# Key transposes ahead of the whole product, and the gate columns' product with w_out turned round

**Profile.** How to read it: one execution, slowest core, us unless ns; L and a number is a source line. 1 busy time by engine, 2 the same in 40 slices (tenths; PEclk the granted TensorE clock), 3 DMA queues, 4 the chain that set the end, 5 groups by cost and what they waited for, 6 DMA issues and landing times.

```text
span 914.3 us, 29619 instructions
## 1 busy us (share of the span) xinstructions
PE 841.5 (92%) x12005; PEld 693.1 (76%) x12006; DVE 489.4 (54%) x882; ACT 341.0 (37%) x628; POOL 327.1 (36%) x373
## 2 busy tenths in 40 slices
PE   4999889999999999999999999982699999999995
PEld 3665557788778877877788788881588999989985
DVE  2577657766676677667767732425473333333331
ACT  1444444444644454445535522311442222122220
POOL 6344445454434443444344203902032222222211
PEclk9999988999999999999999999995799999999998
DMA  7434211111121112111211110006501111111111
GB/s 257 131 106 137 84 53 45 41 41 40 40 75 41 40 40 74 41 41 40 75 32 31 26 56 17 35 16 254 215 29 45 44 34 43 41 43 40 37 44 30
DMA packets 44634, 58.35 MB, mean 64 GB/s; under 512 B 8424, under 2 KB 36856, under 8 KB 43616
## 3 DMA queue, kind: packets, MB, share of 16 engines
q1 hardware_dynamic: 40992, 46.15, 16.8%
q0 software_dynamic: 3520, 10.44, 3.7%
HBM read 42.41 MB, written 9.84 MB: 57 GB/s over the span
## 4 chain that ended last, share of the span: by engine, by line
PE 43%; DVE 3%; DMA 2%; issue 2%; POOL 1%; ACT 1%; DVEq 0%; POOLq 0%; ACTq 0%
PE banks L1662 12%; PE banks L1676 11%; PE banks L1515 8%; PE banks L1533 5%; PE banks L1693 2%; DMA xs<-kept_rows,index_now 1%; PE banks L1642 1%; ACT experts L854 1%; PE banks L1453 1%; DVE xr L1005 0%; PE banks L1465 0%; PE banks L1443 0%; DMA out<-ys,index_now 0%; PE banks L1371 0%; PE banks L1325 0%
## 5 line engine op out<-in xcount | busy, mean ns | idle before, releaser
L1515 PE MATMUL banks<-xr,w12r 128*128 128x512 f32 x864 | 222.6, 404 | 0.6 <-DVE xr L1005 0.5
L1515 PEld LDWEIGHTS banks<-xr,w12r 128*128 128x128 f32 x864 | 156.2, 189 | 37.2 <-DVE xr L1005 2.5
L1662 PE MATMUL banks<-experts,kept 128*128 x486 | 123.7, 409 | 8.9 <-DVE experts L1256 8.1
L1676 PE MATMUL banks<-experts,kept 128*128 x624 | 115.1, 340 | 0.0
L1662 PEld LDWEIGHTS banks<-experts,kept 128*128 128x128 f32 x486 | 92.2, 194 | 30.0 <-issue 9.6
L1533 PE MATMUL banks<-kept,hr 128*128 128x392 f32 x576 | 112.1, 346 | 0.0
L1676 PEld LDWEIGHTS banks<-experts,kept 128*128 128x128 f32 x624 | 107.3, 188 | 0.0
L566 POOL TENSOR_TENSOR kb<-keys,beta_sb 128x384 f32<-128x384 f32 x24 | 29.1, 1214 | 210.5 <-PE banks L1475 210.5
L1533 PEld LDWEIGHTS banks<-kept,hr 128*128 128x128 f32 x576 | 100.7, 188 | 2.0
L697 ACT ACTIVATE inv<-banks 128x512 f16<-128x512 f32 x96 | 57.1, 595 | 62.8 <-PE banks L1371 62.3
L931 DVE TENSOR_TENSOR picked<-inv,masks_sb 128x512 f16<-128x512 f16 x96 | 48.5, 505 | 50.4 <-ACT inv L697 49.9
(11 more groups left out here) (160 smaller groups left out, 1296.8 us busy)
## 6 DMA issues: line engine op xcount, KB each, us to landing
raw<-in_moe_w SPq DMA_DIRECT2D x6, 1536.0 KB, 7.6
kq<-in_qT SPq DMA_DIRECT2D x24, 256.0 KB, 2.7
vals<-in_v SPq DMA_DIRECT2D x25, 192.0 KB, 3.3
kept_rows<-rows SPq DMA_DIRECT2D x6, 770.0 KB, 4.8
kraw<-in_k SPq DMA_DIRECT2D x24, 192.0 KB, 2.5
w3T<-in_w3T SPq DMA_DIRECT2D x8, 512.0 KB, 4.7
w<-in_w SPq DMA_DIRECT2D x8, 384.0 KB, 3.9
xT<-yT SPq DMA_DIRECT2D x48, 64.0 KB, 2.3
```

Of the source, the lines that this page charges most:

```text
L1515: last = mm(psum[:, UP + w, :], w12r[:, p, w, k, j * P:(j + 1) * P], xr[:, r, k, :], start=(k == 0 and p == r), stop=(k == KT - 1 and p == 1))
L1662: last = mm(psum[:, f, :], xsr[:, w, p, k, :], experts[:, bass.ds(slot * (2 * WE) + at, FF // 2)], start=(k == 0 and p == r), stop=(k == K ...
L1676: last = mm(psum[:, 4 + w, 0:DM], hTr[:, p, k, :], experts[:, bass.ds(slot * (2 * WE) + at, DM)], start=(k == 0 and p == r), stop=(k == FT ...
```

**Starting point.**

| | before |
|---|---|
| median of 3 runs | 916.21 us |
| profiled execution, its own time | 916.15 us |
| span in the profile | 914.3 us |
| mean granted TensorE clock | 0.971 |
| TensorE products busy | 841.5 us (92%) |
| VectorE, ScalarE, GpSimd busy | 489.4, 341.0, 327.1 us |
| gate columns (L1494), busy | 11.1 us, 48 instructions |
| folds (L1485), busy | 54.1 us, 128 instructions |
| key transposes (L1311), busy | 16.9 us, 96 instructions |
| first unit's key transposes, keys ready at | 9.6 us |

**Computes.**

```python
# B, H, S, D = 4, 8, 768, 48: delta-rule attention
k_n = k / (np.linalg.norm(k, axis=-1, keepdims=True) + 1e-06)
for t in range(S):
    y[:, :, t] = np.einsum('bhd,bhde->bhe', q[:, :, t], state)
    v_old = np.einsum('bhde,bhd->bhe', state, kt)
    state = state + bt[:, :, :, None] * np.einsum('bhd,bhe->bhde', kt, vt - v_old)
# 3072 tokens of width 384: gated layer, d_ff 1024
x = (((x @ w1) * (x @ w2)) @ w3) @ w_out
# 8 experts, the best one for each token
logits = x @ w_gate + modality_bias[modality_id]
e_idx = np.argmax(logits, axis=1)
probs = softmax(logits)
out[mask_e] = gate_w * (np.maximum(x[mask_e] @ w1[e], 0.0) @ w2[e])
```

**Change tried.** In every turn the transposes of the next unit's keys come right behind the second dense piece and ahead of the whole product; ScalarE's copies change places in the same way. In turn 0 the gate columns are computed transposed: `wg` (8 columns) is the stationary side and `woT` moves in halves of 512 columns, so there are 6 products, none in the first place, and 1, 2, 1 and 2 in the next four. ScalarE copies each half of the 8 x 1024 result to SBUF (`wgo`, in the unused `xT`), and in the sixth place TensorE turns it back with 8 transposes.

```diff
+        wgo = xT[0:E, 0:2, :].rearrange("p k n -> p (k n)")
...
         def gates_of(u, at):
-            return range(4 * at, 4 * at + 4) if u == 0 else range(0)
+            return {1: (0,), 2: (1, 2), 3: (3,), 4: (4, 5)}.get(at, ()) if u == 0 else ()
...
# ScalarE
+            def take_gate_rows(half):
+                act.wait_ge(q["wgo_done"], half + 1)
+                nc.scalar.activation(wgo[:, half * FF // 2:(half + 1) * FF // 2], psum[0:E, UP + half, :], ACT.Copy
+                                     ).then_inc(q["wgo_rows"], 1)
...
             def dense(u, at):
+                if u == 0 and at in (2, 4):
+                    take_gate_rows(at // 2 - 1)
...
                 dense(u, 1)
+                if live(u + 1):
+                    take_kT(u + 1)
                 if live(u - 1):
                     take_whole_x(u - 1)
-                if live(u + 1):
-                    take_kT(u + 1)
                 if live(u):
                     take_right(u, 1)
...
# VectorE
             def take_gate():
-                dve.wait_ge(q["wgo_done"], 1)
+                dve.wait_ge(q["wgo_turned"], 1)
...
# TensorE
                 for n in products:
-                    k, m = n // KT, n % KT
-                    last = mm(psum[:, UP, k * E:(k + 1) * E], woT[:, m, k * P:(k + 1) * P], wg[:, m, :],
+                    half, m = n // KT, n % KT
+                    last = mm(psum[0:E, UP + half, :], wg[:, m, :], woT[:, m, half * FF // 2:(half + 1) * FF // 2],
                               start=(m == 0), stop=(m == KT - 1))
-                if products[-1] == FT * KT - 1:
-                    last.then_inc(q["wgo_done"], 1)
+                    if m == KT - 1:
+                        last.then_inc(q["wgo_done"], 1)
+
+            def logit_transposes():
+                pe.wait_ge(q["wgo_rows"], 2)
+                for k in range(FT):
+                    last = nc.tensor.transpose(psum[:, UP, k * E:(k + 1) * E], wgo[:, k * P:(k + 1) * P],
+                                               planes[0:E, 0:E])
+                last.then_inc(q["wgo_turned"], 1)
...
             def dense(u, at):
                 if gates_of(u, at):
                     logit_columns(gates_of(u, at))
+                if u == 0 and at == 5:
+                    logit_transposes()
...
                 dense(u, 1)
+                if live(u + 1):
+                    key_transposes(u + 1)
                 if live(u - 1):
                     whole_x(u - 1)
-                if live(u + 1):
-                    key_transposes(u + 1)
                 if live(u):
                     first_pair(u)
```

More of the change, by code:

```diff
@@ L225, in plane64 @@
             return planes64[:, k:k + 1, :].to_broadcast([P, n, R])
-        names = """const_in wprep_in w_out_in w3_in w12_in wgo_done wgo_taken w34_done w34_upper w34_taken
+        names = """const_in wprep_in w_out_in w3_in w12_in wgo_done wgo_rows wgo_turned wgo_taken w34_done w34_upper w34_taken
             key_pad_clear state_clear squared summed rooted root_added
```

**Estimate beforehand.** The prediction took TensorE to bound the kernel where the change acts, busy 92% of the span. From 916.2 us, -2.3 + 1.2 for the moved transposes and copies and -1.8 for the gate product gave 913.3 us, range 909.8 to 917.2.

**Effect.** The edit hardly moved the run time (-0.22%).

Median of 19 runs after the change 914.58 us (912.28 to 916.99), of 19 runs of the kernel before 916.40 us (914.90 to 920.53). The ratio is 0.9978, 95% interval 0.9969 to 0.9988: 0.22% faster, about 2.0 us. The profiled execution spans 913.4 us, against 914.3 before.

The account below looks back on a forecast made before the run.

Parts of the forecast that it names:

- turn 0 about 1 us: Turn 0: six gate products of 512 columns cost 6.2 or 11.7 us against 11.1, so it loses about 1 us.
- the first folds 1.4 us less a part that is still slow: First four fold passes, 2.98 us before, 1.58 at full pace: long products bring full pace sooner, saving up to 1.4 us.
- the moved transposes take 0.2 us off a turn: Some 23 turns: transposes behind a full-width piece, two small groups together; 0.2 us off, kept in about half, -2.3 us.
- this counts where TensorE doesn't wait: Turns without a TensorE wait, about half of them: the 0.2 us saved there is kept, -2.3 us.
- ScalarE's copy of the keys delay the next pair by up to 0.2 us in six turns: Waiting turns: keys copied before the whole product, next pair's right half up to 0.2 us later, perhaps six turns, +1.2 us.
- The 1.1 us: First part, moved transposes and copies: net gain of -2.3 us in non-waiting turns and +1.2 us in waiting turns.
- the 1.8 us: Second part, gate product turned round in turn 0: gain in turn 0 and the first four fold passes, -1.8 us.

**Why the prediction was nearly right in its number and wrong in half of its reasons.**

The prediction was 913.3 us, faster; the time came out at 914.58 us against 916.40, ratio 0.9978 (0.9969 to 0.9988).

The words used here: the scores close each turn. In the next turn follow TensorE's whole product, the first pair (the products of `nm` and `corr`) and the second pair (`inv` and `corr`, 64x128). Ahead of the second pair stands the pick, VectorE's product of ScalarE's copy with a mask, and its transposition into `corr`. The beta mask is another product, by GpSimd (`mb`), and so are the squares of later keys (`ksq`), which VectorE sums. The folds w3 @ [w_out | w_out @ w_gate] run in turns 1 to 5.

**The main cause of the gain: the gate columns' product in turn 0.** With this half of the change alone the kernel took 914.98 us against 916.98 of the kernel before, ratio 0.9968 (0.9957 to 0.9980); with the moved transposes alone it took 916.61 us, ratio 0.9999 (0.9985 to 1.0013).

**The prediction gave turn 0 about 1 us, and the first folds 1.4 us less a part that is still slow: -1.8 us in all.** The mechanism was right and the first effect even larger. Six products of 512 columns in place of 24 of 8, and none of them in the last place, bring the scores that close turn 0 at 28.12 us instead of 29.89. They also bring TensorE to full pace sooner: the same scores group takes 1.10 us instead of 1.99, and the first four fold passes 1.58 us instead of 2.98. In the traces of all four kernels with the old product the first four fold passes were slow (2.19 to 2.98 us), in those of all four with the new one they took 1.58 us. By the first pair of turn 1 the changed kernel was 4.51 us ahead, the moved transposes' part included. What I missed was that the larger part would be handed back before the turn was over.

**Why 4.5 us became about 2 in the timed runs.** GpSimd squares keys of the unit after next, VectorE sums them, and this sum stood in VectorE's order ahead of the pick that feeds the second pair. In turn 1 TensorE then waited 2.77 us (0.56 before), and the lead shrank to 2.32 us. The clock fell too: in the 4 us behind the wait the granted clock was 0.58 (1.00 ahead of it), and four fold passes took 2.74 us instead of 1.58, so the lead at the next scores was 1.11 us. The trace after has such slow fold pieces in four turns (1, 2, 3, 5), the trace before in two, besides the first folds (4 and 5). With the sum moved behind the pick the waits fell from 12.5 to 5.0 us in the kernel before and from 20.7 to 9.9 us in the changed one, and the distance between the medians grew from 2.0 to 5.2 us (903.87 and 898.68 us). The two profiled spans were 1.8 us apart, as their lead of 2.83 us in turn 2 went back to 0.78 by turn 23. The Trainium skill, TensorE: Matmul & The Clock Gate, section "What's actually happening", has just two levels for this clock, 1.2 and 2.4 GHz; the 0.58 over these 4 us is in line with that, as mostly the lower one with some of the upper.

**The prediction had the moved transposes take 0.2 us off a turn, and about half of the turns keep it: -2.3 us.** The size was right: the first pair comes 0.25 us sooner after the scores in turn 9 (at 7.41 us, before 7.66). The step that failed is that this counts where TensorE doesn't wait. I took a turn without a listed wait for a turn bound by TensorE. It was at balance: before, the second pair started at 207.50 us, just as the work ahead of it ended, and VectorE had delivered at 207.45 (206.74 + 0.71). The 0.25 us taken off TensorE ahead of that point came back as a wait: 0.26 us in the trace after, at an unchanged distance of 10.8 us from scores to second pair. In each of turns 2 to 23 this distance is the same in both traces within 0.02 us.

**The prediction had ScalarE's copy of the keys delay the next pair by up to 0.2 us in six turns: +1.2 us.** The copy that the pick needs did end later against the scores, by 0.09 us in turn 9 (8.94 us, before 8.85), but it isn't what limited the pair. The order of ScalarE's copies was the same in the changed kernel with GpSimd's squares and mask held back until the second pair was done. There the wait was gone, the stretch from scores to second pair was 10.37 us, and the kernel took 887.00 us. What dates the pick in the ordinary turns is GpSimd's beta mask: the pick reads two SBUF tensors while the mask, which reads SBUF as well, runs. It takes 0.78 us, or 1.02 with the sum late, instead of 0.42, and it ends 0.27 to 0.30 us behind the mask in each of turns 0 to 21 of the kernels before and after. With GpSimd held in the kernel before as well (897.26 us) the change is worth 10.3 us between the medians, 6.0 us between the profiled spans, against 2.0 us as delivered. The Trainium skill, SBUF — State Buffer, section "Who interferes with whom", says that a VectorE instruction with two SBUF inputs contends with a GpSimd instruction that reads SBUF; the trace agrees in 0.42 against 1.02 us. The same section of the Trainium skill calls it an exclusive lock. By an estimate from that and the pick's 0.42 us, the pick would end 0.42 us behind the mask; the trace has 0.27 to 0.30, and GpSimd's recorded spans are rough.

**The number.** The prediction's gain was 2.9 us, of which 1.1 net from the moved transposes and 1.8 from the gate product; the medians are 1.8 us apart and the ratio makes it 2.0. The 1.1 us can't be measured: with the moved transposes alone the ratio was 0.9999 (0.9985 to 1.0013), which doesn't exclude them, but the trace of that kernel shows the first pair sooner and the second not. That the 1.8 us were met (2.0 between the medians with this half alone, 1.8 to 3.9 by the interval of the ratio) is in part luck, as two errors went opposite ways: the lead of turn 1 was far larger than forecast, at 4.51 us, and the waits and slow fold pieces that took most of it back were not forecast at all. How the 2 us of the timed runs divide over turns 1 to 5 stays open. In the one pair of traces the lead was gone by the end of the attention, executions of the same kernel differ by about 5 us, and the number of turns with a slow fold piece differs from trace to trace (three before, four after, four with the gate half alone).

**What to carry to other kernels.**

A turn in which the profile lists no wait on the busiest engine can still be bound by another one that arrives at the same instant. Before counting time taken off an engine, look one step on at what its next group waits for and when that was ready: here 0.05 us ahead, and the next saving was worth nothing. Prefetching for later units belongs behind the work that the present unit waits for, both in an engine's order and in time: moving one small sum was worth 13.1 us, over six times the change. Holding GpSimd's squares and mask back until the second pair, with the sum at the end of the turn, was worth another 6.6 us in the kernel before and 11.7 in the changed one.

**What the runs showed of the hardware.**

- Not expected: a VectorE product of two SBUF tensors, 128x512 f16, took 0.42 us in turn 9 with GpSimd's products held back and 0.78 to 1.12 us beside GpSimd's 128x512 f32 product in turn 9 of four other kernels, and it ended 0.27 us behind GpSimd's in each. In turns 0 to 21 of the kernels before and after it ended 0.27 to 0.30 us behind, whether GpSimd's product took 1.04 us or 1.49.
- A stretch of 2.77 us without TensorE work, which ended at 39.34 us, was followed by 4 us at a granted clock of 0.58. In the same trace waits of 2.23 and 2.06 us, which ended at 59.69 and 80.51 us, were followed by 0.57 and 0.58 (60 to 64 and 81 to 85 us). But the wait of 2.19 us that ended at 102.08 us was followed by a fold piece at the full 1.58 us, and in the kernel before one of 1.91 us by a piece of 2.98. The length of the wait alone doesn't tell.
- At the start the records show a granted clock of 1.00 (28 to 32 us in the kernel before), while the passes took nearly twice their later time (1.99 us for the scores, 1.10 later). The pace there has to be read from the durations.
